# Order of copies, banks and weight splits in a fused attention, gate and mixer kernel

## The chip, the cores and the metric

The kernel runs on one core of a Trainium2 chip. Its time is the device time of one execution in microseconds (us), taken as the median of several runs; one more execution was profiled, and all rows of a trace are from that one.

## The reference

Three layers run one behind the other on B = 4 sequences of S = 576 tokens with 512 features, all in float32:

```python
x = attention(rotate(q), rotate(k), v)        # 8 heads of 64, softmax over 576 keys
xk = mu_k * x + (1 - mu_k) * x_prev           # x_prev: the token before
xr = mu_r * x + (1 - mu_r) * x_prev
k = relu(xk @ w_k)                            # 512 -> 1024
x = sigmoid(xr @ w_r) * (k * k @ w_v)         # 1024 -> 512, gated
h = relu(x.T @ w_tok1) @ w_tok2               # over tokens: 576 -> 256 -> 576
u = x + h.T
out = u + relu(u @ w_ch1) @ w_ch2             # over channels: 512 -> 1536 -> 512
```

## The kernel before

Every product of float32 matrices is made of three matmuls of reduced operands: each operand is split into a high part (`_hi`) and a rest (`_lo`), and hi by hi, lo by hi and hi by lo are added in PSUM (lines 971 to 973). To split, one engine rounds (mostly ScalarE) and another subtracts (VectorE or GpSimd). The five engines run programs of their own, written out by hand, in the order of their code; semaphores hold them together. A program that waits holds up everything that stands behind the wait.

The stages, with the profile's times: attention over 32 heads to about 365 us; the gated stage in 8 chunks of 288 tokens to about 619; token mixing to about 671; channel mixing to the end.

In the gated stage VectorE mixes the next chunk while TensorE multiplies this one: `mix` (lines 1566 and 1575) makes xk and xr with their rests, and counts `mix_lo`, 2 * KD = 8 for a chunk. It also makes the rests `k_lo` (L1644) and the gate (L1655, L1649). TensorE does a chunk's products with w_k (8 groups f of 12 matmuls), w_r and w_v.

GpSimd meanwhile prepares weights. At first it splits the two token weights (`TOK_UNITS`, L794 to L800, staged in `stage_w`). Then it makes 24 pieces of channel weights (`weigh_piece`, L803 to L824). SyncE loads the pieces and stores them in DRAM again, two ahead (`piece_load`, `piece_store`). `stage_w` and the tiles of the pieces share a place in SBUF, so that one group waits for the other: SyncE waits for `w_lo` before the first piece.

Channel mixing is a product of two matrices, each done by a scheme of seven products on half blocks instead of eight. There are nine steps: three parts of the 1536 channels (PARTS) times three groups of 768 tokens (GROUPS). Step i has `up(i, q)` and `down(i, q)`, q = 0 to 6. The operands of `up` are combinations of blocks of u. For group s GpSimd combines (`combine_u`, L837 to L846), ScalarE rounds (`round_u`, L1381) and GpSimd makes the rest (`rest_u`, L851); group 2 is prepared while step 0 goes down. The operands of `down` are combinations of the results of `up`: VectorE combines (`combine_h`, L1748 and L1750), ScalarE rounds (`round_h`, L1441), VectorE makes the rest (`rest_h`, L1757 and L1760).

The results of `down` leave PSUM in pieces. The first product belongs to three blocks of the output, and it stays in PSUM for the fourth as well. ScalarE copies it to `down_copy` (`down_first_copy`, L1448), and GpSimd adds the copy to three blocks (`add_first`, L870), two of them blocks that VectorE adds other products to as well (`out_half` L1776, `out_whole` L1800, `out_last` L1807). `down(j, 1)` adds into the banks of the first product, so it waits for the copies (`down_first`), and `down(j, 3)` waits for `out_half(j, 2, d)`:

```python
if q == 1:
    pe.wait_ge(down_first, j * KP + d + 1)
if q == 3:
    pe.wait_ge(out12_half, j * KP + d + 1)
```

`up` uses banks 0 to 3 of PSUM, `down` banks 4 to 7 (`down_bank`), and from step to step a bank is free when VectorE has added what stood there; thus `down(j, 0)` waits for `out12` of the step before, which `out_whole(j - 1, 6)` counts. In the last part finished rows of y are turned by transposes (`turn_out`), staged by ScalarE (`stage`) and stored by SyncE; `turn_end` does the last three tiles. In step i VectorE's loop finishes step j = i - 1.

Of the kernel before, what the change touches and what calls it, by code (L numbers as in the profile page):

```python
# [7 lines left out]
ALU = mybir.AluOpType  # L8
# [6 lines left out]
def attention_rwkv_mixer(nc: bass.Bass, q, k, v, mu_k, mu_r, w_k, w_v, w_r,  # L15
# [79 lines left out]
    with ExitStack() as ctx:  # L95
# [255 lines left out]
        out12_last = sem("out12_last")  # L351
        out_turned = sem("out_turned")
# [173 lines left out]
        def _(sp):  # L526
# [86 lines left out]
            for n, (_, sources, _, _, tiles) in enumerate(TOK_UNITS):  # L613
                for src, lo, hi in sources:
                    if hi - lo == P:
                        dst = stage_w[:, n, 0:tiles * src.shape[2]].rearrange("p (t n) -> p t n", t=tiles)
                    else:
                        dst = stage_w[lo:hi, n, FULL * TOK:NT * TOK]
                    sp.dma_start(dst, src).then_inc(tok_w_in[n], 16)

# [40 lines left out]
            sp.wait_ge(w_lo, N_W)  # L661
# [7 lines left out]
            sp.wait_ge(piece_kept, 32 * len(PIECES))  # L669
            sp.wait_ge(r_ready, KD * CHUNKS)  # L670
# [28 lines left out]
        def _(pool):  # L699
# [94 lines left out]
            for n, (size, sources, hi, lo, _) in enumerate(TOK_UNITS):  # L794
                pool.wait_ge(tok_w_in[n], 16 * len(sources))
                g.tensor_copy(hi, stage_w[:, n, 0:size]).then_inc(w_hi, 1)
                pool.wait_ge(w_hi, HALF_UNITS + n + 1)
                g.tensor_tensor(lo, stage_w[:, n, 0:size], hi, ALU.subtract).then_inc(w_lo, 1)
# [26 lines left out]

            for n in range(len(PIECES)):
                weigh_piece(n)

# [24 lines left out]
            def add_first(j, n):  # L853

                half, k = ((0, 1), (1, 1), (1, 0))[n]
                x = x_block(2 * (j % GROUPS) + half, k)
                if n == (0 if j < STEPS - 1 else 2):
                    pool.wait_ge(down_first, (j + 1) * KP)
                if j < STEPS - 1:
                    if n == 0:  # L860
                        pool.wait_ge(out21, j + 1)
                    elif n == 1:
                        pool.wait_ge(out22, (j + 1) * KP)
                    else:
                        pool.wait_ge(out12, j + 1)
                    if last_part(j):
                        x = y_block(j, half, k)
                elif n == 2:
                    pool.wait_ge(out12, j - GROUPS + 1)
                g.tensor_tensor(x, x, in_pairs(down_copy[:, :, :]), ALU.add).then_inc(first_added, 1)  # L870
# [3 lines left out]
            for s in range(GROUPS):  # L874
                rest_u(s, 0)
                combine_u(s, 1)
                rest_u(s, 1)
                combine_u(s, 2)
                rest_u(s, 2)
                combine_u(s, 3)  # L880
                rest_u(s, 3)
                combine_u(s, 4)
                for q in range(4, PRODUCTS):
                    rest_u(s, q)
            for j in range(STEPS):
                for n in (range(3) if j < STEPS - 1 else (2, 1, 0)):
# [4 lines left out]
        def _(pe):  # L891
# [247 lines left out]
            def down(j, q, turning=False):  # L1139
                n = (j * PRODUCTS + q) % H_RING  # L1140
                bank = down_bank(q)
# [7 lines left out]
                if q == 2:  # L1149
                    if j:  # L1150
# [24 lines left out]
            def turn_out(first_m, end):  # L1175

                for m in range(first_m, end):
# [50 lines left out]
        def _(act):  # L1228
# [215 lines left out]
            def down_first_copy(j, d):  # L1444
                act.wait_ge(down_product, j * PRODUCTS * KP + d + 1)
                if d == 0 and j:
                    act.wait_ge(first_added, 3 * j)
                a.activation(down_copy[:, d, :], psum[:, down_bank(0) + d, 0:BLK], ACT.Copy).then_inc(down_first, 1)  # L1448

            for i in range(STEPS + 1):  # L1450
# [41 lines left out]
        def _(dve):  # L1492
# [269 lines left out]
            def out_half(j, q, d):  # L1762
# [5 lines left out]
                if q in (2, 3) and j == STEPS - 1:  # L1768
                    dve.wait_ge(first_added, 3 * j + q - 1)
# [6 lines left out]
                d_.tensor_tensor(to, in_pairs(banks(down_bank(q) + d, 1)), x,  # L1776
                                 ALU.add).then_inc({2: out12_half, 3: out22_half, 5: out22}[q], 1)

            def out_whole(j, q):
# [20 lines left out]
                d_.tensor_tensor(to, in_pairs(banks(down_bank(q), KP)), x, ALU.add).then_inc({1: out11, 4: out21, 6: out12}[q], 1)  # L1800

            def out_last(j, d):
# [4 lines left out]
                d_.tensor_tensor(y_block(j, 1, 0)[:, d:d + 1], in_pairs(banks(down_bank(6) + d, 1)), x, ALU.add).then_inc(out12_last, 1)  # L1807

            for i in range(STEPS + 1):
# [15 lines left out]
                if i < STEPS:  # L1825
# [19 lines left out]
                if i == STEPS - 1:  # L1845
                    rest_h(i, 0)
                    rest_h(i, 1)
# [46 lines left out]
```

## Time and profile before

| | us |
|---|---|
| median of 3 runs | 979.39 (977.62 to 979.66) |
| the profiled execution | 978.02 |
| its span in the trace | 976.2 |
| TensorE busy (matmuls) | 933.1 (96% of the span) |
| TensorE busy (weight loads, beside the matmuls) | 881.2 (90%) |
| VectorE busy | 782.3 (80%) |
| ScalarE busy | 549.6 (56%) |
| GpSimd busy | 530.9 (54%) |

The span runs from the first to the last instruction in the trace; 1.8 us of the profiled execution's time lie around it. The mean granted clock of TensorE over the span is 0.991 of full speed. In a timeline each line has the start in us from the span's start, the duration in us, the engine, the line of the code, and the operation with its output and inputs; x2 means that two of a kind are drawn together, and the bracket says how long the engine had been idle before and what ended that.

### The profile page before, as it was taken

Reading aid. Unit: us, or ns where it says so; the run is one execution under the profiler, and the core shown is the slowest. Engines: PE = TensorE matmul, PEld = TensorE weight load, DVE = VectorE, ACT = ScalarE, POOL = GpSimd, SP = SyncE. Lnnn points to the kernel's source line nnn. Section 1 sums busy time; section 2 is a strip of 40 time slices with the busy share of each in tenths; the row PEclk is TensorE's granted clock in tenths of the full one; section 3 lists DMA queues with packets and bytes.
Section 4 is the critical chain, followed back from the end, with each engine's and each line's share of the span. In section 5 each row is a group of like instructions: output and inputs, shape, how many; then the busy total and the mean of one; then the engine's idle time right before and its main releaser. Section 6 shows DMA issues by size and latency. Waiting matters only on the chain.

```text
span 976.2 us, 17788 instructions
## 1 busy us (share of the span) xinstructions
PE 933.1 (96%) x6192; PEld 881.2 (90%) x6192; DVE 782.3 (80%) x1264; ACT 549.6 (56%) x1264; POOL 530.9 (54%) x568
## 2 busy tenths in 40 slices
PE   4999999999999989999999999999979999999988
PEld 3888888888888879899999999989869999999987
DVE  5888888888888869999999995544767787787785
ACT  3999999999999964443545443134332233222334
POOL 6887887877887427777777730028852222102222
PEclk9999999999999999999999999999989999999999
DMA  4223223332222102554554421615547684688303
GB/s 109 67 78 86 78 72 92 101 78 64 57 52 63 33 14 85 153 157 147 156 149 145 143 80 63 240 47 245 226 193 294 248 297 172 250 291 310 107 26 130
DMA packets 143706, 131.87 MB, mean 135 GB/s; under 512 B 67184, under 2 KB 123536, under 8 KB 143632
## 3 DMA queue, kind: packets, MB, share of 16 engines
q1 hardware_dynamic: 143344, 130.60, 41.1%
q8 instruction: 41, 0.67, 0.3%
q10 hardware_dynamic: 288, 0.33, 0.1%
q14 instruction: 33, 0.27, 0.1%
HBM read 87.56 MB, written 43.34 MB: 134 GB/s over the span
## 4 chain that ended last, share of the span: by engine, by line
PE 73%; ACT 16%; issue 5%; DVE 5%; DMA 0%; SPq 0%; DVEq 0%; ACTq 0%
PE psum L971 18%; PE psum L973 18%; PE psum L972 18%; ACT probs L1254 5%; PE psum L959 5%; PE psum L939 4%; PE psum L921 4%; ACT pT_hi L1267 3%; ACT pT_whole L1267 3%; PE psum L953 3%; ACT qT L1237 2%; PE psum L910 2%; ACT o_lo L1274 2%; PE psum L1058 1%; DVE k_lo L1644 1%
## 5 line engine op out<-in xcount | busy, mean ns | idle before, releaser
L939 PE MATMUL psum<-ident,probs 128*128 128x128 f32 x800 | 120.0, 274 | 5.2 <-ACT pT_whole L1267 5.2
L1525 DVE TENSOR_REDUCE neg_max<-psum 128x1 f32<-128x576 f32 (+1 forms) x160 | 119.8, 749 | 5.0 <-PE psum L921 3.4
L1254 ACT ACTIVATE probs<-psum,neg_max 128x576 f32<-128x576 f32 (+1 forms) x160 | 118.1, 738 | 5.7 <-DVE neg_max L1525 4.1
L939 PEld LDWEIGHTS psum<-ident,probs 128*128 128x128 f32 x800 | 94.6, 140 | 18.9 <-ACT pT_whole L1267 12.1
L870 POOL TENSOR_TENSOR xT<-xT,down_copy 128x768 f32<-128x768 f32 x21 | 40.3, 1931 | 131.0 <-DVE xT L1800 128.5
L921 PE MATMUL psum<-kT_hi,qT 128*128 128x288 f32 x320 | 100.8, 330 | 2.5 <-DVE kT_lo L1509 1.4
L971 PE MATMUL psum<-h_op,w_slot 128*128 128x384 f32 x252 | 88.6, 351 | 9.1 <-ACT down_copy L1448 5.9
L921 PE MATMUL psum<-kT_lo,qT 128*128 128x288 f32 x320 | 90.7, 298 | 0.0
L971 PE MATMUL psum<-u_op,w_slot 128*128 128x384 f32 x252 | 85.3, 338 | 3.5 <-DVE c L1723 1.3
L1267 ACT ACTIVATE pT_hi<-psum 128x320 fp32r<-128x320 f32 (+1 forms) x192 | 84.0, 455 | 7.2 <-PE psum L939 4.9
L972 PE MATMUL psum<-h_op,w_slot 128*128 128x384 f32 x252 | 86.6, 344 | 0.0
L973 PE MATMUL psum<-h_op,w_slot 128*128 128x384 f32 x252 | 86.6, 344 | 0.0
L973 PE MATMUL psum<-u_op,w_slot 128*128 128x384 f32 x252 | 84.5, 335 | 0.0
L972 PE MATMUL psum<-u_op,w_slot 128*128 128x384 f32 x252 | 84.4, 335 | 0.0
L1542 DVE TENSOR_TENSOR pT_lo<-psum,pT_hi 128x320 fp32r<-128x320 f32 (+1 forms) x128 | 66.0, 536 | 17.6 <-ACT pT_hi L1267 16.3
L971 PE MATMUL psum<-xk_hi,w_hi 128*128 128x288 f32 x256 | 77.2, 301 | 2.0 <-DVE xT L1649 0.9
L959 PE MATMUL psum<-pT_hi,v_pair 128*128 128x320 f32 (+1 forms) x224 | 75.6, 352 | 2.3 <-DVE pT_hi L1542 2.2
L971 PE MATMUL psum<-k_hi,w_hi 128*128 128x288 f32 x256 | 75.9, 297 | 0.0
L972 PE MATMUL psum<-xk_lo,w_hi 128*128 128x288 f32 x256 | 75.9, 296 | 0.0
L973 PE MATMUL psum<-xk_hi,w_lo 128*128 128x288 f32 x256 | 75.5, 295 | 0.0
L972 PE MATMUL psum<-k_lo,w_hi 128*128 128x288 f32 x256 | 75.5, 295 | 0.0
L973 PE MATMUL psum<-k_hi,w_lo 128*128 128x288 f32 x256 | 75.3, 294 | 0.0
(166 smaller groups left out, 2943.4 us busy)
## 6 DMA issues: line engine op xcount, KB each, us to landing
u_op<-u_kept SPq DMA_DIRECT2D x42, 768.0 KB, 6.0
u_kept<-u_op SPq DMA_DIRECT2D x21, 768.0 KB, 3.2
w_slot<-up_w_kept SPq DMA_DIRECT2D x21, 512.0 KB, 7.1
w_slot<-down_w_kept SPq DMA_DIRECT2D x21, 512.0 KB, 4.8
raw_piece<-in_moe_w_ch_dram SPq DMA_DIRECT2D x96, 64.0 KB, 2.6
up_w_kept<-piece_hi SPq DMA_DIRECT2D x12, 448.0 KB, 2.8
up_w_kept<-piece_lo SPq DMA_DIRECT2D x12, 448.0 KB, 3.7
down_w_kept<-piece_hi SPq DMA_DIRECT2D x12, 448.0 KB, 2.8
```

Source lines behind the costliest of these rows:

```text
L870: g.tensor_tensor(x, x, in_pairs(down_copy[:, :, :]), ALU.add).then_inc(first_added, 1)
L921: ins = t.matmul(bank[:, x, 0:HALF], qT[i][:, tile * P:(tile + 1) * P], keys[:, x * HALF:(x + 1) * HALF], start=(n == 0), stop=(n == 1))
L939: ins = t.transpose(bank[:, at:at + P], probs[i][:, tile, at_key:at_key + P], ident[:, :])
L953: ins = t.matmul(o_bank[:, 0:width], raw_v[i][:, j, :], pT_whole[s][:, place(s, j), :], start=(j == 0), stop=False)
L959: ins = t.matmul(o_bank[:, 0:width], v_pair[i][:, j, :], x, start=(j == 0 and a == 0), stop=(j == FULL))
L971: t.matmul(dst, a, x, start=start, stop=False, skip_group_check=more)
L972: t.matmul(dst, a, y, start=False, stop=False, skip_group_check=more)
L973: return t.matmul(dst, b, x, start=False, stop=stop, skip_group_check=more)
L1254: a.activation(probs[i][0:m, tile, :].rearrange("p (x n) -> p x n", x=2), score_banks[(NT * kk + tile) % 2][0:m, :, 0:HALF], ACT.Exp, bias ...
L1267: a.activation(dst, bank, ACT.Copy).then_inc(turn_hi, 1)
L1525: d_.tensor_reduce(neg_max[0:m, at:at + 1], score_banks[at][0:m, :, 0:HALF], AX.XY, ALU.max, negate=True).then_inc(maxed, 1)
L1542: d_.tensor_tensor(dst, bank, src, ALU.subtract).then_inc(turn_lo, 1)
```

## The change

Three things are edited.

First, the weights. SyncE's loads of the token weights move behind the last store of a piece, and its wait for `w_lo` goes. GpSimd's splits of the token weights move behind the 24 pieces, and the first piece waits for `mix_lo` of 4 * KD, which is the end of the second chunk's mixing.

Second, the order of ScalarE and of GpSimd around the first down step. ScalarE's two copies of the first product move ahead of `round_u(2, 4)` to `round_u(2, 6)`, and these are put between the roundings of h. GpSimd's `combine_u(s, 2)` and `combine_u(s, 3)` move one place ahead.

Third, the last step. `down(8, q)` uses banks 0 to 3, where the others use 4 to 7, and the turned tiles use other banks. The first product is copied to `up_copy`, not to `down_copy`. `down(8, 0)` and `down(8, 2)` wait for the banks' last readers of `up` (`c12_ready`, `c21_ready`) where they waited for `out12` and `out21`; the transposes lose these waits. Of the three adds of the copy two move from GpSimd to VectorE (`add_last`, with a semaphore of its own), and `rest_h(8, 0)` and `rest_h(8, 1)` go behind one each of `out_half(7, 5, d)`.

```diff
@@ (helpers) @@
-        def down_bank(q):
-            return 6 if q in (2, 3, 4) else 4
+        def down_bank(j, q):
+            return (2 if q in (2, 3, 4) else 0) + (0 if j == STEPS - 1 else 4)
 
         def turn_bank(m):
 
-            if m < PER:
-                return 6 + m % 2
-            return {TILES - 3: 0, TILES - 2: 1, TILES - 1: 3}.get(m, 2 + m % 2)
+            return {TILES - 3: 4, TILES - 2: 5, TILES - 1: 7}.get(m, 6 + m % 2)
+
+        def copied(j):
+
+            return up_copy if j == STEPS - 1 else down_copy
@@ (SyncE) @@
             sp.wait_ge(span_out, 2 * HEADS)
-            for n, (_, sources, _, _, tiles) in enumerate(TOK_UNITS):
-                for src, lo, hi in sources:
...
-                    sp.dma_start(dst, src).then_inc(tok_w_in[n], 16)
...
-            sp.wait_ge(w_lo, N_W)
             sp.wait_ge(x_scaled, HEADS // 2 + 1)
             piece_load(0)
             piece_load(1)
...
             sp.wait_ge(piece_kept, 32 * len(PIECES))
+            for n, (_, sources, _, _, tiles) in enumerate(TOK_UNITS):
+                for src, lo, hi in sources:
...
+                    sp.dma_start(dst, src).then_inc(tok_w_in[n], 16)
             sp.wait_ge(r_ready, KD * CHUNKS)
             for q in range(PRODUCTS):
                 load_up_w(0, q)
@@ (GpSimd) @@
-            for n, (size, sources, hi, lo, _) in enumerate(TOK_UNITS):
...
-            pool.wait_ge(w_lo, N_W)
-            g.memset(wt1_lo[0:TAIL, FULL, :].bitcast(F32), 0.0).then_inc(tail_zeroed, 1)
...
+            pool.wait_ge(mix_lo, 4 * KD)
             for n in range(len(PIECES)):
                 weigh_piece(n)
+            for n, (size, sources, hi, lo, _) in enumerate(TOK_UNITS):
...
+            pool.wait_ge(w_lo, N_W)
+            g.memset(wt1_lo[0:TAIL, FULL, :].bitcast(F32), 0.0).then_inc(tail_zeroed, 1)
@@ add_first(j, n) @@
-                if n == (0 if j < STEPS - 1 else 2):
+                if n == 0:
                     pool.wait_ge(down_first, (j + 1) * KP)
...
+                if j == STEPS - 1:
+                    pool.wait_ge(out21, j - GROUPS + 1)
...
-                g.tensor_tensor(x, x, in_pairs(down_copy[:, :, :]), ALU.add).then_inc(first_added, 1)
...
+                g.tensor_tensor(x, x, in_pairs(copied(j)[:, :, :]), ALU.add).then_inc(first_added, 1)
@@ (GpSimd, channel stage) @@
             for s in range(GROUPS):
                 rest_u(s, 0)
                 combine_u(s, 1)
+                combine_u(s, 2)
                 rest_u(s, 1)
-                combine_u(s, 2)
+                combine_u(s, 3)
                 rest_u(s, 2)
-                combine_u(s, 3)
                 rest_u(s, 3)
                 combine_u(s, 4)
...
             for j in range(STEPS):
-                for n in (range(3) if j < STEPS - 1 else (2, 1, 0)):
+                for n in range(3 if j < STEPS - 1 else 1):
                     add_first(j, n)
@@ down(j, q) (TensorE) @@
                 if q == 0:
-                    if j:
+                    if j == STEPS - 1:
+                        pe.wait_ge(c12_ready, STEPS)
+                    elif j:
                         pe.wait_ge(out12, j)
...
                 if q == 2:
-                    if j:
+                    if j == STEPS - 1:
+                        pe.wait_ge(c21_ready, STEPS)
+                    elif j:
                         pe.wait_ge(out21, j)
@@ turn_out, turn_end (TensorE) @@
-                        pe.wait_ge(c21_ready, STEPS)
...
-                pe.wait_ge(c12_ready, STEPS)
@@ down_first_copy(j, d) and the loop of ScalarE @@
-                if d == 0 and j:
+                if d == 0 and j == STEPS - 1:
+                    act.wait_ge(c21_ready, STEPS)
+                elif d == 0 and j:
                     act.wait_ge(first_added, 3 * j)
...
                 if i == 1:
-                    for q in range(2, PRODUCTS):
-                        round_u(2, q)
+                    round_u(2, 2)
+                    round_u(2, 3)
                 if i:
                     for d in range(KP):
                         down_first_copy(i - 1, d)
+                    if i == 1:
+                        round_u(2, 4)
                     for q in range(3, PRODUCTS):
                         round_h(i - 1, q)
+                        if i == 1 and q < 5:
+                            round_u(2, q + 2)
@@ out_half(j, q, d), out_whole(j, q), add_last(n) (VectorE) @@
                 if q in (2, 3) and j == STEPS - 1:
-                    dve.wait_ge(first_added, 3 * j + q - 1)
+                    dve.wait_ge(last_added, q - 1)
...
                     if j == STEPS - 1:
-                        dve.wait_ge(first_added, 3 * j + 3)
+                        dve.wait_ge(first_added, 3 * j + 1)
...
+            def add_last(n):
+
+                j = STEPS - 1
+                dve.wait_ge(down_first, (j + 1) * KP)
+                dve.wait_ge(first_added, 3 * (j - GROUPS + 1))
+                x = x_block(2 * (j % GROUPS) + 1, n)
+                d_.tensor_tensor(x, x, in_pairs(copied(j)[:, :, :]), ALU.add).then_inc(last_added, 1)
@@ (loop of VectorE) @@
+                if i == STEPS:
+                    add_last(0)
                 if i:
                     rest_h(j, 3)
                     out_whole(j, 1)
+                    if i == STEPS:
+                        add_last(1)
                     out_half(j, 2, 0)
...
                     for d in range(KP):
                         out_half(j, 5, d)
-                if i == STEPS - 1:
-                    rest_h(i, 0)
-                    rest_h(i, 1)
+                        if i == STEPS - 1:
+                            rest_h(i, d)
                 if 0 < i < STEPS:
                     out_whole(j, 6)
```

## Rows read from the trace of the kernel before

**Rows 1.** Timeline of TensorE, 383 to 400 us.

```profile
383.98 0.29 PE L971 MATMUL psum<-k_hi,w_hi 128*128 128x288 f32 x1
...
389.84 0.29 PE L973 MATMUL psum<-k_hi,w_lo 128*128 128x288 f32 x1
...
399.59 0.40 PE L971 MATMUL psum<-xk_hi,w_hi 128*128 128x288 f32 x1 [0.92 <-DVE xT L1649]
```

**Rows 2.** Timeline of TensorE, 711 to 736 us.

```profile
711.86 0.33 PE L971 MATMUL psum<-h_op,w_slot 128*128 128x384 f32 x1
...
713.77 0.34 PE L973 MATMUL psum<-h_op,w_slot 128*128 128x384 f32 x1
...
720.04 0.66 PE L971 MATMUL psum<-h_op,w_slot 128*128 128x384 f32 x1 [5.94 <-ACT down_copy L1448]
...
735.38 0.33 PE L971 MATMUL psum<-u_op,w_slot 128*128 128x384 f32 x1
```

**Rows 3.** Timeline of TensorE, 948 to 960 us.

```profile
948.33 0.66 PE L971 MATMUL psum<-h_op,w_slot 128*128 128x384 f32 x1 [3.12 <-DVE y L1800]
...
959.08 0.42 PE L971 MATMUL psum<-h_op,w_slot 128*128 128x384 f32 x1
```

**Rows 4.** Windows: length, busy PE, PEld, DVE, ACT, POOL, granted clock, DMA share, GB/s.

```profile
718.00:720.00 2.00, 0.00 (x0) 0.00 (x0) 0.00 (x0) 2.00 (x5) 1.86 (x2) 0.70 0.00 0
947.00:948.00 1.00, 0.00 (x0) 0.00 (x0) 1.00 (x2) 0.00 (x0) 0.00 (x0) 0.75 0.00 0
948.00:954.00 6.00, 5.67 (x18) 5.70 (x19) 4.61 (x5) 1.72 (x3) 3.35 (x2) 0.50 0.02 4
```

**Rows 5.** Timeline of GpSimd, 370 to 573 us.

```profile
370.17 1.34 POOL L796 CAST wt_hi<-stage_w 128x1280 fp32r<-128x1280 f32 x1 [0.83 <-DMA stage_w<-in_moe_w_tok_dram]
...
383.51 0.46 POOL L810 TENSOR_TENSOR piece_s<-raw_piece 128x128 f32<-128x128 f32 x1 [4.32 <-DMA raw_piece<-in_moe_w_ch_dram]
...
570.86 1.36 POOL L824 TENSOR_TENSOR piece_lo<-piece_s,piece_hi 128x512 fp32r<-128x512 f32 x1
```

**Rows 6.** Timeline of VectorE, 366 to 400 us.

```profile
372.11 2.85 DVE L1644 TENSOR_TENSOR k_lo<-sq_k,k_hi 128x288 fp32r<-128x288 f32 x1
...
388.49 1.16 DVE L1566 SCALAR_TENSOR_TENSOR mixed<-xT,mu,prev_part 128x288 f32<-128x288 f32 x2
...
397.83 1.34 DVE L1575 TENSOR_TENSOR xr_lo<-mixed,xr_hi 128x288 fp32r<-128x288 f32 x2
```

**Rows 7.** Timeline of VectorE, 572 to 585 us.

```profile
577.28 0.85 DVE L1566 SCALAR_TENSOR_TENSOR mixed<-xT,mu,prev_part 128x288 f32<-128x288 f32 x2
...
583.06 1.06 DVE L1575 TENSOR_TENSOR xr_lo<-mixed,xr_hi 128x288 fp32r<-128x288 f32 x2
```

**Rows 8.** Timeline of TensorE at the start of the token stage.

```profile
619.96 0.47 PE L971 MATMUL psum<-xn_hi,wt_hi 128*128 128x512 f32 x1 [0.33 <-DVEq L1685]
```

**Rows 9.** Timeline of ScalarE, 717 to 720 us.

```profile
717.22 1.58 ACT L1381 ACTIVATE u_op<-u_t 128x768 fp32r<-128x768 f32 x2 [4.36 <-POOL u_t L846]
...
719.43 0.85 ACT L1448 ACTIVATE down_copy<-psum 128x384 f32<-128x384 f32 x2
```

**Rows 10.** Timelines of GpSimd and VectorE, 712 to 718 us.

```profile
712.93 1.83 POOL L851 TENSOR_TENSOR u_op<-u_t,u_op 128x768 fp32r<-128x768 f32 x1 [1.04 <-ACT u_op L1381]
714.84 2.27 POOL L846 TENSOR_TENSOR u_t<-xT,u_t 128x768 f32<-128x768 f32 x1
...
715.67 2.24 DVE L1750 SCALAR_TENSOR_TENSOR h_t<-c,c 128x768 f32<-128x768 f32 x1
```

**Rows 11.** Timeline of VectorE, 944 to 962 us.

```profile
944.75 2.57 DVE L1757 SCALAR_TENSOR_TENSOR h_op<-c,h_op 128x768 fp32r<-128x768 f32 x1
...
960.90 0.95 DVE L1760 TENSOR_TENSOR h_op<-c,h_op 128x768 fp32r<-128x768 f32 x1
```

**Rows 12.** Timeline of GpSimd, 942 to 960 us.

```profile
942.17 4.34 POOL L870 TENSOR_TENSOR y<-y,down_copy 128x768 f32<-128x768 f32 x2 [25.46 <-DVE y L1800]
...
953.12 6.01 POOL L870 TENSOR_TENSOR xT<-xT,down_copy 128x768 f32<-128x768 f32 x3 [2.38 <-ACT down_copy L1448]
```

More of the change, by code:

```diff
@@ L351, in attention_rwkv_mixer @@
         out12_last = sem("out12_last")
+        last_added = sem("last_added")
         out_turned = sem("out_turned")
@@ L612, in _ @@
             sp.wait_ge(span_out, 2 * HEADS)
-            for n, (_, sources, _, _, tiles) in enumerate(TOK_UNITS):
-                for src, lo, hi in sources:
[L615 to L618, printed above, removed]
-                    sp.dma_start(dst, src).then_inc(tok_w_in[n], 16)
             def piece_load(n):
@@ L669, in _ @@
             sp.wait_ge(piece_kept, 32 * len(PIECES))
+            for n, (_, sources, _, _, tiles) in enumerate(TOK_UNITS):
+                for src, lo, hi in sources:
+                    if hi - lo == P:
+                        dst = stage_w[:, n, 0:tiles * src.shape[2]].rearrange("p (t n) -> p t n", t=tiles)
+                    else:
+                        dst = stage_w[lo:hi, n, FULL * TOK:NT * TOK]
+                    sp.dma_start(dst, src).then_inc(tok_w_in[n], 16)
             sp.wait_ge(r_ready, KD * CHUNKS)
@@ L856, in add_first @@
                 x = x_block(2 * (j % GROUPS) + half, k)
-                if n == (0 if j < STEPS - 1 else 2):
+                if n == 0:
                     pool.wait_ge(down_first, (j + 1) * KP)
[L859 to L869, printed above, removed]
-                g.tensor_tensor(x, x, in_pairs(down_copy[:, :, :]), ALU.add).then_inc(first_added, 1)
+                if j == STEPS - 1:
+                    pool.wait_ge(out21, j - GROUPS + 1)
+                elif n == 0:
+                    pool.wait_ge(out21, j + 1)
+                elif n == 1:
+                    pool.wait_ge(out22, (j + 1) * KP)
+                else:
+                    pool.wait_ge(out12, j + 1)
+                if last_part(j) and j < STEPS - 1:
+                    x = y_block(j, half, k)
+                g.tensor_tensor(x, x, in_pairs(copied(j)[:, :, :]), ALU.add).then_inc(first_added, 1)
             pool.wait_ge(piece_lo_ready, 2 * len(PIECES))
@@ L1140, in down @@
                 n = (j * PRODUCTS + q) % H_RING
-                bank = down_bank(q)
+                bank = down_bank(j, q)
                 pe.wait_ge(down_w_in[q], 16 * (j // GROUPS + 1))
@@ L1445, in down_first_copy @@
                 act.wait_ge(down_product, j * PRODUCTS * KP + d + 1)
-                if d == 0 and j:
+                if d == 0 and j == STEPS - 1:
+                    act.wait_ge(c21_ready, STEPS)
+                elif d == 0 and j:
                     act.wait_ge(first_added, 3 * j)
-                a.activation(down_copy[:, d, :], psum[:, down_bank(0) + d, 0:BLK], ACT.Copy).then_inc(down_first, 1)
+                a.activation(copied(j)[:, d, :], psum[:, down_bank(j, 0) + d, 0:BLK], ACT.Copy).then_inc(down_first, 1)
             for i in range(STEPS + 1):
@@ L1775, in out_half @@
                     dve.wait_ge(out22_half, j * KP + d + 1)
-                d_.tensor_tensor(to, in_pairs(banks(down_bank(q) + d, 1)), x,
+                d_.tensor_tensor(to, in_pairs(banks(down_bank(j, q) + d, 1)), x,
                                  ALU.add).then_inc({2: out12_half, 3: out22_half, 5: out22}[q], 1)
@@ L1799, in out_whole @@
                     dve.wait_ge(out12_half, KP * (j + 1))
-                d_.tensor_tensor(to, in_pairs(banks(down_bank(q), KP)), x, ALU.add).then_inc({1: out11, 4: out21, 6: out12}[q], 1)
+                d_.tensor_tensor(to, in_pairs(banks(down_bank(j, q), KP)), x, ALU.add).then_inc({1: out11, 4: out21, 6: out12}[q], 1)
+            def add_last(n):
[4 more added lines that the diff above has]
+                d_.tensor_tensor(x, x, in_pairs(copied(j)[:, :, :]), ALU.add).then_inc(last_added, 1)
             def out_last(j, d):
@@ L1806, in out_last @@
                 x = x_block(2 * (j % GROUPS) + 1, 0)[:, d:d + 1]
-                d_.tensor_tensor(y_block(j, 1, 0)[:, d:d + 1], in_pairs(banks(down_bank(6) + d, 1)), x, ALU.add).then_inc(out12_last, 1)
+                d_.tensor_tensor(y_block(j, 1, 0)[:, d:d + 1], in_pairs(banks(down_bank(j, 6) + d, 1)), x, ALU.add).then_inc(out12_last, 1)
             for i in range(STEPS + 1):
```

8 lines of the change are left out of this document (4 added, 4 removed).

## Prediction

> **What bounds the kernel now.** I read the page's busy times first, then its forty slices, then TensorE's timeline for the stretches where it pauses, then the other engines there. TensorE is busy for 933 of 976 us, so only its pauses can be won back. Three places hold most of what the edits touch.
>
> First, the opening of the gated stage. The last matmul of chunk 0 starts at 389.84 and the fifth group of chunk 1 (f=4) at 399.59 [rows 1]. The 44 matmul steps between the first two of those rows take 5.86 us, 0.133 each, so four groups of 12 would need 6.4 us and f=4 could start at 396.37. 3.2 us are lost, to VectorE's mixing.
>
> Second, the first down step. down(0,0) runs from 711.86 to 713.94, and down(0,1) starts at 720.04, released by ScalarE's copy [rows 2]. Its matmuls are 0.174 us apart (11 steps from 711.86 to 713.77), so a whole down step (84 matmuls) is 14.6 us; this one takes 23.5 (711.86 to 735.38): 8.9 lost.
>
> Third, the last down step starts at 948.33 after 3.12 us of waiting for VectorE [rows 3].
>
> In both late places the granted clock fell to half in the pause (0.70 in 718 to 720, 0.75 in 947 to 948) and stayed there for a while: 18 matmuls in 948 to 954 in 5.67 us [rows 4], 0.315 each instead of 0.174, so a fall costs about 2.6 us on top of the pause.
>
> **Token weights behind channel weights, these behind the second mixing.** Now GpSimd splits token weights from 370.17 and is busy until 379.19, when it waits 4.32 us for the first piece; it weighs pieces from 383.51 to 572.2 [rows 5]. VectorE's k_lo at 372.11 takes 2.85 us under the first, and the second mixing takes 10.7 us (388.49 to 399.17) under the second [rows 6]. Chunk 7's mixing, when GpSimd has finished, takes 6.8 (577.28 to 584.12) [rows 7]. After the change GpSimd does nothing from about 369 until the second mixing is through. Even if mixing still began at 388.49, it would end at 395.3 and the gate product behind it at 395.8, before the 396.37 at which TensorE wants it; without the k_lo stalls it begins near 384 and ends near 390.2. So the whole 3.2 us go, and 0 is the lower bound, if some other wait stands behind it.
>
> The price: 24 pieces start at 390.2, not 383.5, and end at 578.9. SP's four token loads, moved behind every piece load and store and behind the wait for the last store, start when the last store has landed, 4.3 us later (estimate: as long as the loads for which GpSimd waited after its splits), and land in as long again: 587.5. The splits take 9.0: 596.5. TensorE's token stage started at 619.96 [rows 8], now at 616.8. So 20.3 us of cover hide them. Were it gone, each us late would cost one. What is behind them on SP (the up weights) is first used after the token stage. The splits now meet chunk 7's k_lo; those are read by the second half of the chunk's products, later than 596.5, so they cost nothing while the cover holds.
>
> **ScalarE's copy ahead of three roundings; GpSimd's order.** ScalarE ran round_u(2,4) to (2,6) from 717.22 and copied from 719.43 [rows 9]. Now the copies stand behind round_u(2,3), whose operand is combined well before. down(0,0)'s first half is ready at about 712.9, its copy at 713.4, and down(0,1) follows without a pause: the 5.9 us go. What is late next is down(0,3). With TensorE at full clock, three products end at 718.1. down(0,3) needs rest_h(0,3), out_whole(0,1) and out_half(0,2,0) on VectorE, and rest_h(0,3) needs round_h(0,3), which still stands behind round_u(2,4) and so behind combine_u(2,4). That one ended at 717.1, and rest_u(2,3) before it had waited 1.04 for ScalarE [rows 10]; rest_u(2,2) had waited as long. With the combinations one place ahead both waits go: 715.1. round_u and round_h are 0.85 each [rows 9]: 716.0, 716.8. rest_h(0,3) then meets GpSimd's rest_u(2,4). On the meeting: VectorE's 944.75 took 2.57 us and ended 0.8 after GpSimd's pair (942.17 to 946.51), where alone it takes 0.95 [rows 11, 12]; VectorE's 715.67, begun under combine_u(2,4), ended 0.8 after it as well [rows 10]. So an instruction of VectorE with both operands in SBUF, begun under one of GpSimd, ends 0.8 after it, and GpSimd's next waits in turn. rest_u(2,4) at 716.1 to 717.9 gives 718.7; out_whole 0.95, out_half 0.55 (estimate, half the columns): 720.2. down(0,3) starts at 720.3, and four products (8.35) with two more such meetings (0.9) end at 729.6, against 735.38: **5.8 us**. TensorE pauses for 2.2 us before down(0,3), 3.1 if up(1) loses less than now. The bounds: 2.1, if rest_h(0,3) stays where it was, and 8.9, if no wait takes the place.
>
> **Last step in its own banks; adds on VectorE.** down(8,0) now waits for c12 of step 8, done long before, and for rest_h(8,0), not for out12. GpSimd's first add after step 7 runs 942.17 to 944.0 (half of the pair, less one meeting [rows 12]). rest_h(8,0), now ahead of out_half(7,5,1), meets it: 944.8, and out_half(7,5,1) 945.3, 1.6 later than now. down(7,6)'s second half waits for that and ends at 946.5, not 945.1. down(8,0) follows at once, its copies go to up_copy and wait for no add, and down(8,1), two transposes, down(8,2), two transposes (2.1, 0.8, 2.1, 0.8) end at 954.4. VectorE is slower: rest_h(8,1) 946.2, out_whole(7,6) 947.6, rest_h(8,2) 948.7, combine_h(8,3) 951.2 and combine_h(8,4) 953.6 (each behind an add of GpSimd, 1.7), then add_last(0), rest_h(8,3), out_whole(8,1), add_last(1) at 0.95 each and out_half(8,2,0): 957.7. down(8,3) starts at 957.8; it started at 959.08 [rows 3]. From there the tail is TensorE's, the same as now: **1.3 us**, with a new pause of 3.4 us in front of down(8,3). GpSimd loses two of its three last adds (6.01 us [rows 12]), but they cost VectorE 1.9 in order. Bounds: -1.3 (half clock behind the pause) and 5.7 (both the pause and the half clock of now gone).
>
> The two adds move between engines that block each other, so I set the rows against a rule. The Trainium skill (Perfetto Trace Analysis, Optimizing Scalar/DVE Operations) says that moving operations between GpSimd and VectorE might not help, as they share a read port. By it the tail's 1.3 would be 0.
>
> **The clock.** It fell after 3.1 us and in 5.9 us of idle time [rows 2 to 4]. The two new pauses are 2.2 to 3.1 and 3.4 long, so neither is safe. A fall costs 2.6 by the rows, 0 at best. I take one fall for the two.
>
> **The sum.** 3.2 + 5.8 + 1.3 - 2.6 = 7.7 us. The profiled execution took 978.02 (span 976.2 and 1.8 around it): 970.3. The median of the runs is 1.4 above it: **971.7 us**.
>
> **Rivals.**
> - No fall: 10.3 us, 969.1. The first new pause is shorter than the one of 3.1; the second is not.
> - A fall in both pauses: 5.1 us, 974.3. For it: a pause of 3.1 was enough; against it: the first may be 2.2.
> - VectorE goes ahead of the waiting add at 951.2: combine_h(8,4) is 1.7 earlier, that pause is 1.7, the tail gives 3.0, no fall: 12.0, 967.4. The meetings I found went the other way.
> - The copy does not do what it is moved for: round_h(0,3) still begins where the copies end now, 719.43 + 0.85, and takes 0.8 [rows 9]; rest_h(0,3) follows at 721.1, down(0,3) starts near 724, and that term is 2.1: 4.0 us, 975.4.
> - Slower: the token weights are late. It decides from the point where each of the 24 pieces takes 0.85 us more (20.3 over 24), is slower than before from 1.17 more each, and at 1.3 more ends 31.2 - 20.3 - 7.7 = 3.2 above before's median, rounded 982.6. Nothing in the rows makes a piece slower than the 7.9 of now.
>
> **The numbers.** One fall 0.40, none 0.20, two 0.24, VectorE ahead 0.04, copy without effect 0.05, token weights late 0.03, gains eaten by waits that I don't see 0.04. A measurement of this kernel tells 0.2% (2 us) from no change. All but the last two are faster: 0.93; the last one the same: 0.04; slower 0.03. The range goes from VectorE ahead to the copy without effect, with 0.4 for the scatter of the runs (2 us before): 967.0 to 975.8.
>
> **What would show it.** Right: f=4 of chunk 1 follows without a pause and the second mixing takes under 7.5 us; the first piece starts at its end; token splits end some 20 us before the token stage; down(0,1) follows down(0,0) at once; pauses stand before down(0,3) and down(8,3), and down(8,3) waits for VectorE's out_half; the granted clock falls behind one of them. Wrong: pauses in later chunks' mixings, a wait for the token weights, down(8,0) waiting, or the pause before down(8,3) much shorter than 3.4.

## The result, and the profile after

The changed kernel takes 970.86 us (median of 4 runs, 970.19 to 972.38) where the kernel before takes 978.50 in the same comparison (4 runs, 977.21 to 979.66). The ratio is 0.9922, with a 95% interval of 0.9908 to 0.9935: 7.6 us less, 6.4 to 9.0. The profiled execution took 970.50, with a span of 968.6.

TensorE's timeline of the changed kernel has these rows in place of those of before (start, duration, line, operation, wait before it):

```profile
391.40 0.29 PE L972 MATMUL psum<-k_hi,w_lo 128*128 128x288 f32 x1
...
397.93 0.30 PE L970 MATMUL psum<-xk_hi,w_hi 128*128 128x288 f32 x1
...
618.20 0.47 PE L970 MATMUL psum<-xn_hi,wt_hi 128*128 128x512 f32 x1 [0.33 <-DVEq L1692]
...
709.53 0.33 PE L970 MATMUL psum<-h_op,w_slot 128*128 128x384 f32 x1
...
718.55 0.41 PE L970 MATMUL psum<-h_op,w_slot 128*128 128x384 f32 x1 [2.62 <-DVE xT L1783]
...
937.95 0.44 PE L970 MATMUL psum<-h_op,w_slot 128*128 128x384 f32 x1 [1.17 <-DVE y L1783]
...
950.25 0.66 PE L970 MATMUL psum<-h_op,w_slot 128*128 128x384 f32 x1 [2.96 <-DVE xT L1783]
...
953.27 0.37 PE L970 MATMUL psum<-h_op,w_slot 128*128 128x384 f32 x1
```

The fifth group of chunk 1 (397.93) has no wait in front of it, where [rows 1] shows 0.92. From the last matmul of chunk 0 (391.40) to it are 6.53 us, where [rows 1] has 9.75 (389.84 to 399.59); the granted clock is 1.00 there in both. The 5.94 us in front of down(0,1) [rows 2] are gone; down(0,3) waits 2.62 instead (718.55). The 3.12 us in front of down(8,0) [rows 3] are gone; the second half of down(7,6) waits 1.17 and down(8,3) 2.96 instead.

What stands behind the 2.62 us is seen on GpSimd, ScalarE and VectorE, which answer to [rows 9, 10]:

```profile
711.09 2.29 POOL L846 TENSOR_TENSOR u_t<-xT,u_t 128x768 f32<-128x768 f32 x1
714.42 4.33 POOL L851 TENSOR_TENSOR u_op<-u_t,u_op 128x768 fp32r<-128x768 f32 x2 [1.04 <-ACT u_op L1382]
```

```profile
710.77 0.49 ACT L1451 ACTIVATE down_copy<-psum 128x384 f32<-128x384 f32 x1 [2.40 <-PE psum L972]
...
713.50 0.85 ACT L1382 ACTIVATE u_op<-u_t 128x768 fp32r<-128x768 f32 x1 [1.20 <-POOL u_t L846]
714.25 0.83 ACT L1442 ACTIVATE h_op<-r 128x768 fp32r<-128x768 f32 x1
```

```profile
715.11 1.97 DVE L1767 TENSOR_TENSOR h_op<-r,h_op 128x768 fp32r<-128x768 f32 x1 [0.91 <-ACT h_op L1442]
717.00 0.94 DVE L1807 TENSOR_TENSOR xT<-psum,xT 128x768 f32<-128x768 f32 x1
717.87 0.54 DVE L1783 TENSOR_TENSOR xT<-psum,xT 128x384 f32<-128x384 f32 x1
```

The first copy starts at 710.77, 1.24 us after down(0,0), and holds up nothing any more. combine_u(2,4) ends at 713.38; round_u(2,4), round_h(0,3) (714.25) and rest_h(0,3) (715.11) follow, the last under GpSimd's rest_u and so 1.97 long; out_whole(0,1) and out_half(0,2,0) end at 718.41, and down(0,3) starts at 718.55.

VectorE's and GpSimd's timelines, where they answer to [rows 5 to 7]:

```profile
384.28 0.85 DVE L1573 SCALAR_TENSOR_TENSOR mixed<-xT,mu,prev_part 128x288 f32<-128x288 f32 x2
...
390.18 1.04 DVE L1582 TENSOR_TENSOR xr_lo<-mixed,xr_hi 128x288 fp32r<-128x288 f32 x2
```

```profile
391.30 0.47 POOL L802 TENSOR_TENSOR piece_s<-raw_piece 128x128 f32<-128x128 f32 x1 [20.40 <-DVE xr_lo L1582]
...
579.26 1.50 POOL L816 TENSOR_TENSOR piece_lo<-piece_s,piece_hi 128x512 fp32r<-128x512 f32 x1
589.84 1.25 POOL L823 CAST wt_hi<-stage_w 128x1280 fp32r<-128x1280 f32 x1 [9.07 <-DMA stage_w<-in_moe_w_tok_dram]
...
598.46 0.31 POOL L827 MEMSET wt_lo<- 64x256 f32 x1
```

The second mixing takes 6.9 us (384.28 to 391.22) where it took 10.7. The token splits end at 598.77, and the token stage starts at 618.20: 19.4 us of cover are left.

The windows view, cut at three pairs of matmuls that every kernel has, tells what each part is worth. The stretches are: from the first xk matmul to the fifth group of chunk 1; from the first matmul of down(0,0) to the first of up(2,0); from the first of down(7,6) to the last transpose. Columns: stretch and its length, busy us of PE, PEld, DVE, ACT, POOL, granted clock, DMA share, GB/s. Before:

```profile
354.70:399.60 44.90, 42.89 (x307) 41.53 (x305) 39.25 (x57) 19.69 (x50) 26.25 (x28) 0.97 0.27 83
711.87:735.38 23.51, 17.57 (x85) 17.02 (x85) 14.99 (x15) 8.89 (x12) 13.07 (x8) 0.85 0.47 185
942.95:971.76 28.81, 25.37 (x145) 24.35 (x144) 21.00 (x21) 10.56 (x17) 12.03 (x6) 0.88 0.22 83
```

and after:

```profile
355.53:397.94 42.41, 42.41 (x307) 42.20 (x306) 31.83 (x63) 21.46 (x55) 10.07 (x14) 0.95 0.07 22
709.53:727.94 18.41, 15.43 (x86) 14.49 (x86) 14.71 (x15) 8.04 (x11) 13.51 (x7) 1.00 0.58 229
935.55:963.95 28.40, 24.02 (x144) 23.10 (x144) 21.28 (x23) 10.56 (x17) 8.44 (x4) 0.94 0.21 80
```

The opening of the gated stage is 2.5 us shorter (44.90 to 42.41), the first down step 5.1 (23.51 to 18.41), the last stretch 0.4 (28.81 to 28.40). Another 0.7 lies between the first two (399.60 to 711.87 is 312.27, 397.94 to 709.53 is 311.59), in up(1) for the most part. The first stretch starts 0.8 later (354.70 to 355.53), in the attention, which the change doesn't touch. With -0.2 of small remainders this is the span's 7.6. The opening's 2.5 is less than the 3.2 between 9.75 and 6.53, because the stretch begins where the clock had fallen, and there it stayed low for longer in the changed kernel (0.95 over the stretch against 0.97).

Of the first down step's 5.1 us, about 3.1 are pause (5.94 before; 2.62 and 0.22 now), and about 2 are the clock, which didn't fall in it this time (1.00 against 0.85).

### The profile page after: what moved, and what is told of

Same layout as the page of the kernel before. It is cut to its first block, busy times and chain, and to the rows that moved or that the text cites. A ratio compares the mean times of both kernels' runs of the same rounds, so it can differ in the third digit from the quotient of the medians.

```text
span 968.6 us, 17790 instructions
## 1 busy us (share of the span) xinstructions
PE 930.4 (96%) x6192; PEld 879.7 (91%) x6192; DVE 777.0 (80%) x1266; ACT 549.6 (57%) x1264; POOL 525.9 (54%) x566
## 4 chain that ended last, share of the span: by engine, by line
PE 76%; ACT 16%; DVE 4%; issue 4%; DMA 0%; SPq 0%; DVEq 0%; ACTq 0%
PE psum L970 19%; PE psum L972 19%; PE psum L971 19%; ACT probs L1255 5%; PE psum L958 5%; PE psum L938 4%; PE psum L920 4%; ACT pT_whole L1268 3%; ACT pT_hi L1268 3%; PE psum L952 3%; ACT qT L1238 2%; PE psum L909 2%; ACT o_lo L1275 1%; PE psum L1057 1%; DVE h_op L1767 1%
## 5 line engine op out<-in xcount | busy, mean ns | idle before, releaser
L938 PEld LDWEIGHTS psum<-ident,probs 128*128 128x128 f32 x800 | 96.0, 142 | 19.0 <-ACT pT_whole L1268 12.5
L869 POOL TENSOR_TENSOR xT<-xT,down_copy 128x768 f32<-128x768 f32 x18 | 34.3, 1913 | 124.2 <-DVE xT L1807 124.0
L970 PE MATMUL psum<-h_op,w_slot 128*128 128x384 f32 x252 | 86.8, 345 | 7.1 <-DVE xT L1783 5.8
L972 PE MATMUL psum<-h_op,w_slot 128*128 128x384 f32 x252 | 85.1, 338 | 0.0
L971 PE MATMUL psum<-h_op,w_slot 128*128 128x384 f32 x252 | 85.0, 337 | 0.0
```

The costliest lines, as they stand in the source:

```text
L869: g.tensor_tensor(x, x, in_pairs(copied(j)[:, :, :]), ALU.add).then_inc(first_added, 1)
L938: ins = t.transpose(bank[:, at:at + P], probs[i][:, tile, at_key:at_key + P], ident[:, :])
L970: t.matmul(dst, a, x, start=start, stop=False, skip_group_check=more)
L971: t.matmul(dst, a, y, start=False, stop=False, skip_group_check=more)
L972: return t.matmul(dst, b, x, start=False, stop=stop, skip_group_check=more)
```

## The experiments

The table has the times of all kernels, and the three stretches of each from its windows view, with the granted clock behind them. The microseconds against before are the ratio's, times 978.5, with its interval.

| kernel | us against before | gated opening | first down step | last stretch |
|---|---|---|---|---|
| before | | 44.90 (0.97) | 23.51 (0.85) | 28.81 (0.88) |
| the change | -7.6 (-9.0 to -6.4) | 42.41 (0.95) | 18.41 (1.00) | 28.40 (0.94) |
| e1, weights alone | -3.5 (-4.9 to -2.3) | 42.36 (0.96) | 22.34 (0.85) | 28.04 (0.94) |
| e2, copies alone | -4.7 (-6.0 to -3.3) | 45.93 (0.95) | 20.27 (0.83) | 27.28 (0.94) |
| e3, last step alone | -1.2 (-2.1 to -0.3) | 46.32 (0.95) | 22.62 (0.85) | 27.26 (1.00) |
| e4, copies, GpSimd as before | -2.9 (-4.0 to -1.8) | 46.18 (0.95) | 20.76 (0.92) | 27.07 (0.94) |
| e5, order without wait | -2.8 (-4.1 to -1.7) | 41.76 (0.97) | 23.60 (0.86) | 28.84 (0.88) |
| e6, wait without order | -0.6 (-1.6 to +0.3) | 43.88 (0.94) | 23.71 (0.86) | 28.82 (0.88) |
| e7, without last-step part | -8.7 (-10.3 to -7.0) | 42.96 (0.94) | 18.97 (0.91) | 28.82 (0.88) |
| e8, three pauses reordered | -14.4 (-16.2 to -12.5) | 42.46 (0.95) | 16.74 (1.00) | 24.12 (1.00) |
| e9, last adds on GpSimd | -7.6 (-9.4 to -6.0) | 42.65 (0.95) | 18.82 (0.91) | 28.34 (0.94) |
| e10, five pauses reordered | -14.5 (-16.3 to -12.6) | 42.91 (0.94) | 18.60 (1.00) | 23.28 (1.00) |

**Each part alone (e1 to e3).** e1 takes SyncE's and GpSimd's hunks of the change:

```diff
+            pool.wait_ge(mix_lo, 4 * KD)
             for n in range(len(PIECES)):
                 weigh_piece(n)
+            for n, (size, sources, hi, lo, _) in enumerate(TOK_UNITS):
...
```

> Only the move of the token weights behind the channel weights, with the new wait; the rest as before. Account: the two traces give this part 2.5 us (the fifth group of chunk 1 stands 1.4 us earlier although the first gated matmul stands 1.1 us later), so the time is 2.5 us under before, the second mixing takes under 7.5 us, no pause stands in front of that group, and the token stage does not wait. Rival, the first gated matmul's 1.1 us belongs to the change: 1.4 us. Rival, the token splits at the end of the gated stage give it back: 0.

The opening is as short as in the change, whether or not the other parts are there, and the token stage waits for nothing. The rivals of 0 and of 1.4 us lie outside the interval, which ends at -2.3. The stretch says the same: the first xk matmul stands at 354.81, 0.1 from where it stands in before, and the group 2.4 us earlier. From the last matmul of chunk 0 to the group are 6.53 us, as in the change.

e2 takes the order of ScalarE and GpSimd:

```diff
                 combine_u(s, 1)
+                combine_u(s, 2)
                 rest_u(s, 1)
...
-                    for q in range(2, PRODUCTS):
-                        round_u(2, q)
+                    round_u(2, 2)
+                    round_u(2, 3)
...
```

> Only the order of ScalarE's copies and roundings and of GpSimd's combinations. Account: 5.7 us under before, with the pause in front of down(0,1) gone and one of 2.5 to 3 us in front of down(0,3) in its place; if the granted clock falls in that pause, 2.6 us less, 3.1. Rival, the gain in the first down step needs the earlier start that the weights gave it: under 3 us with the clock unmoved.

It gives 4.7 us without the weights' help, so the rival fell. In its profile the pause is that of the change, but the clock fell in it (0.83 in the stretch). Before has 0.85 there, so the first down step is 3.2 us shorter at nearly the same clock: this is the pause's worth, and the rest of the change's 5.1 is the clock's.

e3 takes the last step's hunks:

```diff
+            return (2 if q in (2, 3, 4) else 0) + (0 if j == STEPS - 1 else 4)
...
+                if i == STEPS:
+                    add_last(0)
...
+                        if i == STEPS - 1:
+                            rest_h(i, d)
```

> Only the last step: banks of its own, two adds on VectorE, order of the rests. Account: the pause of 3.1 us in front of down(8,0) becomes one of 1.2 in front of the second half of down(7,6) and one of 3 to 3.5 in front of down(8,3); 0.4 us under before if the clock falls in it, 1.7 if it does not. Rival, the three terms are not independent and this one carries more, 3 us or more. Rival by the shared port: 0.

1.2 us, between the two values for the clock, and in its profile the clock did not fall. The rival of 3 us and more fell. The rule's 0 lies outside the interval (-2.1 to -0.3), but whether the orders or the clock gave the 1.2 us is another question; see e7 and e9.

**What in the copies' part does it (e4).** ScalarE's hunks alone; against e2 the edit is

```diff
                 combine_u(s, 1)
-                combine_u(s, 2)
                 rest_u(s, 1)
-                combine_u(s, 3)
+                combine_u(s, 2)
                 rest_u(s, 2)
+                combine_u(s, 3)
                 rest_u(s, 3)
```

> The order of ScalarE as in the change, GpSimd's order as before. Account: combine_u(2,4) ends about 2 us later than with the new order, so round_u(2,4), round_h(0,3) behind it and rest_h(0,3) are 2 us later, the pause in front of down(0,3) is 4.5 to 5 us, and the gain is 3.7 us with the clock unmoved, 1.1 with a fall. Rival, GpSimd's order does nothing here: 5.7 us as with both.

GpSimd's combine_u(2,4) and TensorE's pause in front of down(0,3), in the timelines of e4:

```profile
716.77 2.29 POOL L846 TENSOR_TENSOR u_t<-xT,u_t 128x768 f32<-128x768 f32 x1
```

```profile
724.21 0.41 PE L971 MATMUL psum<-h_op,w_slot 128*128 128x384 f32 x1 [4.03 <-DVE xT L1780]
```

In e4 down(0,0) starts at 713.77 and this instruction ends 5.3 us later (719.06); in the change it ends at 713.38, 3.9 after 709.53. The pause in front of down(0,3) is 4.03 us, not 2.62. So GpSimd's order is worth 1.4 us by the pause. A wait in up(1), ahead of the step, is shorter with it as well (0.86 us in e4, 0.38 in e2), so about 1.9 us in all, near the 2 expected, though the pause of 4.5 to 5 did not come. ScalarE's copies alone remove the whole wait of 5.94, and leave part of it in front of down(0,3).

**What in the weights' part does it (e5, e6).** e5 leaves the new wait out, e6 adds only the wait to the kernel before:

```diff
-            pool.wait_ge(mix_lo, 4 * KD)
             for n in range(len(PIECES)):
                 weigh_piece(n)
```

> Token weights behind channel weights as in the weights part, without the wait for the second mixing, so that the first piece starts as soon as it is loaded. The rest as before. Account: half of the part is enough. The rests k_lo run freely, the mixing starts near 384 us and, under the pieces, takes 10.7 us as before; it ends near 395, the gate's products behind it near 396, at or before the time at which TensorE wants the fifth group of chunk 1. So a pause of at most 0.5 us there, and 3 to 3.5 us under before. Rival: the wait carries the part; a pause of 1 us or more is left and the time is at most 2 us under before.

```diff
+            pool.wait_ge(mix_lo, 4 * KD)
             for n in range(len(PIECES)):
                 weigh_piece(n)
```

> The wait for the second mixing in front of the first piece, with the token weights split first as before. Account: k_lo is held up by the splits as before and the mixing starts near 388.5 us, but it runs freely in 6.8 us and ends at 395.3; the gate's first product ends at 395.8 and the fourth near 397, against 396.4 at which TensorE could go on, if the group wants all of them a pause of up to 0.7 us is left. 2.5 to 3.5 us under before. Rival: the k_lo stalls carry the part; 1.5 us or less.

VectorE's timeline of e5, the first and the last of the mixing:

```profile
384.27 1.17 DVE L1562 SCALAR_TENSOR_TENSOR mixed<-xT,mu,prev_part 128x288 f32<-128x288 f32 x2
...
393.63 1.36 DVE L1571 TENSOR_TENSOR xr_lo<-mixed,xr_hi 128x288 fp32r<-128x288 f32 x2
```

and TensorE's (the last matmul of chunk 0, the fifth group of chunk 1) and VectorE's of e6:

```profile
392.85 0.29 PE L974 MATMUL psum<-k_hi,w_lo 128*128 128x288 f32 x1
...
400.37 0.30 PE L972 MATMUL psum<-xk_hi,w_hi 128*128 128x288 f32 x1
```

```profile
378.23 4.26 DVE L1645 TENSOR_TENSOR k_lo<-sq_k,k_hi 128x288 fp32r<-128x288 f32 x3
...
391.07 0.85 DVE L1567 SCALAR_TENSOR_TENSOR mixed<-xT,mu,prev_part 128x288 f32<-128x288 f32 x2
...
396.96 1.05 DVE L1576 TENSOR_TENSOR xr_lo<-mixed,xr_hi 128x288 fp32r<-128x288 f32 x2
```

In e5 the mixing takes 10.7 us (384.27 to 394.99), as slow as in before, but it starts early enough, and TensorE has no pause. Its clock in this stretch is that of before, so the two can be set side by side: 3.1 us. The wait is not needed. In e6 the mixing takes 6.9 us, but k_lo is still held up and the mixing ends at 398.01. Two pauses of 0.3 us are left inside the first group, whose operands VectorE makes 0.8 us apart.

From the last matmul of chunk 0 to the fifth group, at a clock of 1.00 in each, are 9.75 us in before, 6.53 in e5 (389.63 to 396.16) and 7.52 in e6 (392.85 to 400.37). So in the profiles the order alone gives the whole 3.2 us, and the wait alone 2.2: the two overlap. The runs of e6 show only 0.6, with an interval that holds both 0 and -1.6. As a time the expected 2.5 to 3.5 was wrong, and the rival of 1.5 or less came true; why the runs show less than the 2.2 us of the profile stays open.

**Is the last-step part worth anything (e7, e9).** e7 is the change without it:

```diff
-        def down_bank(j, q):
-            return (2 if q in (2, 3, 4) else 0) + (0 if j == STEPS - 1 else 4)
+        def down_bank(q):
+            return 6 if q in (2, 3, 4) else 4
...
```

> The change without its last-step part (weights and copies as changed, the last step as before). Account: in the traces taken so far the old last step with a short stretch at half clock takes 27.1 to 28.0 us from the first matmul of down(7,6) to the last transpose, the new one 28.4 with such a stretch and 27.3 without; the part gives nothing of its own, and this kernel is within 1 us of the changed one, 7 to 8.5 us under before. Rival, the part's 1.2 us by itself is real and adds up: 6.4 us under before.

8.7 us under before by the ratio, a little more than the account's 7 to 8.5; its median of 970.36 is 0.5 under the change's. The rival's 6.4 lies outside its interval. In the old form the last stretch takes 27.07 to 28.04 at a clock of 0.94 (e1, e2, e4); in the new one 28.34 to 28.40 at 0.94 and 27.26 at 1.00. At the same clock the new form is no faster. That fits its pauses: 1.17 and 2.96 us are together 1.0 more than the 3.12 that went. The profiles of the change and of e3, where the new form gave something (0.4 and 1.5), are those in which the clock fell for less of the stretch than in before, or not at all.

e9 is the change with all three adds of the last copy on GpSimd:

```diff
-                for n in range(3 if j < STEPS - 1 else 1):
+                for n in (range(3) if j < STEPS - 1 else (2, 1, 0)):
                     add_first(j, n)
...
-                if i == STEPS:
-                    add_last(0)
```

> The changed kernel with the last step in its banks, but all three adds of its copy on GpSimd again, in the order of before. Account: an add costs VectorE about as much on GpSimd, by the meetings, as on VectorE itself; down(8,3) starts within 0.5 us of where it does in the changed kernel, counted from the first matmul of down(7,6), and the time is within 1 us of it. Rival, the adds in VectorE's order are 1.9 us of the pause in front of down(8,3): up to 2 us under the changed kernel, 9.5 under before. Rival, the adds had to move, since GpSimd's chain of three ends late: down(8,4) waits for the second and the time is 2 us above the changed kernel.

GpSimd's adds of the copy in e9, and three of VectorE's instructions beside them:

```profile
943.03 7.40 POOL L870 TENSOR_TENSOR xT<-xT,up_copy 128x768 f32<-128x768 f32 x3
```

```profile
941.28 2.60 DVE L1756 TENSOR_TENSOR r<-r,h_t 128x768 f32<-128x768 f32 x1
943.81 2.60 DVE L1758 SCALAR_TENSOR_TENSOR c<-c,h_t 128x768 f32<-128x768 f32 x1
946.32 2.56 DVE L1768 TENSOR_TENSOR h_op<-r,h_op 128x768 fp32r<-128x768 f32 x1
```

The same three of VectorE's instructions in the change, and between them the first of the two adds that moved (L1815):

```profile
941.21 2.60 DVE L1755 TENSOR_TENSOR r<-r,h_t 128x768 f32<-128x768 f32 x1
943.72 2.45 DVE L1757 SCALAR_TENSOR_TENSOR c<-c,h_t 128x768 f32<-128x768 f32 x1
946.09 0.95 DVE L1815 TENSOR_TENSOR xT<-xT,up_copy 128x768 f32<-128x768 f32 x1
946.96 0.95 DVE L1767 TENSOR_TENSOR h_op<-r,h_op 128x768 fp32r<-128x768 f32 x1
```

In e9 each of the three takes 2.6: each waits for an add. The first two wait in the change as well, the first for an add of step 7 and the second for the one add of the copy that GpSimd kept; only the third is new, 2.56 where it takes 0.95. These 1.6 us stand against the 1.9 of two adds on VectorE. down(8,3) starts at 950.36, 14.74 after down(7,6); in the change 14.70 after it, and the median of 971.36 is 0.5 above the change's. The two adds cost VectorE about the same on either engine, as expected. The Trainium skill's sentence (Perfetto Trace Analysis, Optimizing Scalar/DVE Operations) says that such a move might not help, and 28.34 against 28.40 agrees with it.

**The pauses that the change left (e8, e10).** e8 changes only orders: round_h(0,3) ahead of round_u(2,4), out_half(0,2,0) ahead of out_whole(0,1), out_half(7,5,1) ahead of rest_h(8,0), and in the last step

```diff
+                if i == STEPS:
+                    add_last(0)
+                    rest_h(j, 3)
+                    out_half(j, 2, 0)
+                    combine_h(j, 4)
+                    out_half(j, 2, 1)
+                    add_last(1)
+                    rest_h(j, 4)
...
                 if j == STEPS - 1:
+                    pool.wait_ge(last_added, 2)
```

> The changed kernel with VectorE's and ScalarE's order edited at the three pauses it left. First down step: round_h(0,3) ahead of round_u(2,4), out_half(0,2,0) ahead of out_whole(0,1). Step 7: out_half(7,5,1) ahead of rest_h(8,0). Last step: add_last(0), rest_h(8,3) and out_half(8,2,0) ahead of combine_h(8,4) and out_whole(8,1), and GpSimd's add waits for both of VectorE's. Account: these pauses are VectorE's order alone; 2.8, 1.2 and 3.0 us go, and the clock's fall in the last with 1.3: 8.3 us under the changed kernel, 16 under before. Rival: VectorE is full there and the pauses only move to down(8,4) and down(8,5): 4 us under the changed kernel.

964.04 us, 14.4 under before: 6.8 of the 8.3 expected. The last stretch is 24.12 us, 4.3 less than in the change, and the clock stayed at 1.00 through both places. The new order of the last step moves the adds that the change gave to VectorE, so the part that shows no gain at equal clock may be of use here; no run has such an order with the old banks and adds. The first down step is 1.7 us shorter, of the 2.8 expected: down(0,3) starts at once, but its second half waits 1.13 for out_half(0,2,1), which stands behind rest_h(0,4).

e10 makes three more moves, of which the first is

```diff
                     combine_h(j, 3)
...
                     for p in range(FP):
                         take_c22(i, p)
+                    if i == 1:
+                        combine_h(j, 4)
```

> The kernel with three pauses reordered, and three more moves on VectorE: combine_h(0,4) behind take_c22(1), where VectorE is idle for 2 us and TensorE waits 1.3 for take_c22; out_half(0,2,1) ahead of rest_h(0,4), with out_whole(0,1) behind out_half(0,3,0); out_whole(7,6) ahead of rest_h(8,1), so that GpSimd's last add of step 7, for which a transpose waited 1.1 us, starts sooner. Account: 1.3 to 1.5, 1.1 and 1.1 us go, 3.5 us under that kernel, 18 under before. Rival, VectorE is full between 710 and 720 and what moves comes back as a wait for rest_h(0,3) or rest_h(0,4): 2 us or less under that kernel.

965.41 us: the same as e8. The rival was right. A wait of 1.33 us in up(1) went, and the first down step grew from 16.74 to 18.60. VectorE's rest_h(0,3) and GpSimd's instruction beside it, in e8

```profile
714.08 0.94 DVE L1766 TENSOR_TENSOR h_op<-r,h_op 128x768 fp32r<-128x768 f32 x1
714.38 4.87 POOL L851 TENSOR_TENSOR u_op<-u_t,u_op 128x768 fp32r<-128x768 f32 x2 [1.04 <-ACT u_op L1383]
```

and in e10:

```profile
713.73 2.29 POOL L846 TENSOR_TENSOR u_t<-xT,u_t 128x768 f32<-128x768 f32 x1
714.39 2.45 DVE L1766 TENSOR_TENSOR h_op<-r,h_op 128x768 fp32r<-128x768 f32 x1
```

In e8 it began 0.3 us before GpSimd's rest_u, which starts at 714.38, and took 0.94; in e10 GpSimd was still at combine_u(2,4), which starts at 713.73 where e8 has it at 711.04, and rest_h(0,3) took 2.45. The moves in the last step did work there (24.12 to 23.28), within the scatter of the runs.

## Why the prediction was right

The median came out 0.8 us under the 971.7 forecast, and the profiled execution 0.2 above its 970.3. The mechanisms were for the most part as described, place by place. That the sum is nearer than its terms is luck: terms that were too large and one that was too small cancel, as the list shows.

- **Gated opening, 3.2.** Measured 2.5 between the two profiles, but these stand at different clocks (0.97 and 0.95). At equal clock it is 3.1 (before and e5), and where the clock is 1.00 it is the 3.2 of the forecast (9.75 to 6.53). The mechanism was right in its sum. One step of the working was not: that the faster mixing would do even if it still began at 388.49. In e6 it begins late and runs fast, and 1.0 us of the 3.2 stays, in front of the first group's operands, which the working didn't look at. The earlier start alone is enough (e5).
- **The cover of the token weights.** 20.3 us forecast, 19.4 measured, and nothing waited.
- **First down step, 5.8.** Measured 5.1 in the step and 0.5 ahead of it in up(1), where the waits are shorter with GpSimd's order (e2, e4). The wait that takes its place stands before down(0,3), as forecast, with 2.62 for the 2.2 to 3.1. GpSimd's order mattered for the reason given: e4 lacks it and waits 4.03.
- **Last step, 1.3.** Here the sizes were off. Both new pauses came where they were forecast (1.17 for 1.4, 2.96 for 3.4), and down(8,3) waited for VectorE's out_half. But the term with its clock fall was to cost 1.3 (1.3 - 2.6), and the profile shows a gain of 0.4. e7 shows none in the runs: its median without this part is 0.5 us under the change's, within the scatter.
- **The clock, one fall, 2.6.** One fall came, behind the second pause, as taken. It cost 1.45: the nine matmul steps from 950.25 to 953.27 took 3.02 us, where at 0.174 they take 1.57. The fall lasted for nine matmuls and not for the 18 of [rows 4]; this is the term that was mis-sized, and the last step's 1.3 was 0.5 short as well (0.4 and 1.45 are 1.85).
- **What the sum did not hold.** The attention ended 0.8 us later in this execution. It and the shortfall of the first two terms cancel the 1.7 by which the last step with its fall came out better.

The three parts alone add up to 9.4 us (3.5, 4.7 and 1.2), and together they give 7.6; with these intervals that is no contradiction. The first two alone add up to 8.2, and e7, which has both and not the third, shows 8.7. How much of the last-step part's 1.2 us is the clock's doing stays open: e7 shows only that the part doesn't make the stretch shorter at equal clock, and e9 that its adds may stand on either engine.

## What to carry to other kernels

A pause that is removed from the busiest engine can come back at the next instruction that is late; here 5.94 us became 2.62, and 3.12 became 1.17 and 2.96, while the opening's 3.2 us were gone for good. So work out what is late next before you count the gain. Where two engines hold each other up, the order of the start decides (0.94 or 2.45 us for the same instruction), and here moving two adds from one to the other gained nothing. The pauses that a change leaves are then the list of what to reorder: e8 won almost as much again as the change by order and one more wait.

## What the runs showed of the hardware

The length of a pause alone doesn't tell whether the clock falls. In the change the 2.62 us in front of down(0,3) left the granted clock at 1.00 over the step. In e7 the pause there is as long, and TensorE's timeline and the windows view show

```profile
720.30 0.66 PE L968 MATMUL psum<-h_op,w_slot 128*128 128x384 f32 x1 [2.62 <-DVE xT L1777]
```

```profile
717.00:721.00 4.00, 1.38 (x6) 1.09 (x6) 4.00 (x4) 2.76 (x4) 4.00 (x3) 0.90 0.47 197
720.00:724.00 4.00, 3.70 (x13) 3.73 (x14) 3.19 (x5) 0.00 (x0) 3.00 (x2) 0.57 0.70 293
```

with 18.97 us for the step instead of 18.41; in e2, with a pause of 2.65, it fell for longer, and the step took 20.27. The same happens where the attention ends: the old gated opening took 44.90 us at 0.97 and 45.9 to 46.3 at 0.95. So two stretches of different kernels tell a term of about 1 us only where their granted clock is the same.
